# Attention's chunk matmuls contracted over 128 rows, 32 of them zeros, in place of 96

### Which function is being tuned?

```python
def _attn_ref(q, k, v, a_re, a_im):
    B, H, S, D = q.shape                      # 4, 8, 768, 48
    mag = np.sqrt(a_re * a_re + a_im * a_im)
    scale = np.minimum(mag, 0.999) / (mag + 1e-06)
    a_re_n, a_im_n = (a_re * scale, a_im * scale)
    ...
    for t in range(S):
        ar, ai = (a_re_n[:, :, t, :, None], a_im_n[:, :, t, :, None])
        new_re = ar * S_re - ai * S_im
        new_im = ar * S_im + ai * S_re
        kv = np.einsum('bhd,bhe->bhde', k[:, :, t], v[:, :, t])
        S_re, S_im = (new_re + kv, new_im)
        y[:, :, t] = np.einsum('bhd,bhde->bhe', q[:, :, t], S_re)
    return y.astype(np.float32)

def reference(**kwargs):
    attn_out = _attn_ref(**attn_kwargs)
    x = np.ascontiguousarray(attn_out.transpose(0, 2, 1, 3)).reshape(B * S, H * D)
    x = _moe_ref(x=x, **moe_kwargs)           # top-1 expert of each row
    return _moe2_ref(x=x, **moe2_kwargs)      # top-2 experts of each row
```

### What was edited?

The tiles `QT`, `KT`, `V`, `P`, `KN` and `Z` get 128 partitions; the 32 added ones hold zeros. VectorE clears those of `V`, `P` and `KN` at the start and those of `Z` with its clearing before each unit; those of `QT` and `KT` are filled by two DMAs from the cleared part of `V`, behind the first loads. The matmuls of `S`, `Y` and `W` then read all 128 partitions; the columns and counts stay as they were.

```diff
@@ -70,8 +70,9 @@
         E = room[:, 0:2 * C * D].rearrange("p (x c d) -> p x c d", x=2, d=D)
         Q = room[:, 2 * C * D:3 * C * D].rearrange("p (c d) -> p c d", d=D)
         K = room[:, 3 * C * D:4 * C * D].rearrange("p (c d) -> p c d", d=D)
-        QT = sb("QT", [W2, 128, C])
-        KT = sb("KT", [W2, 128, C])
+        QT_all = sb("QT", [128, 128, C])
+        KT_all = sb("KT", [128, 128, C])
+        QT, KT = QT_all[0:W2], KT_all[0:W2]
         stage = sb("stage", [128, 2, 2, STJ, W2])
         sq = sb("sq", [128, 2, 2, STJ, D])
         scan_t = sb("scan_t", [128, 2, 2, 2, D])
@@ -92,12 +93,15 @@
 
         YT = [room_sq[:, 2 * DM:2 * DM + HP * C].rearrange("p (h c) -> p h c", c=C),
               GT_room[:].rearrange("p a b -> p (a b)")[:, 0:HP * C].rearrange("p (h c) -> p h c", c=C)]
-        V = sb("V", [C, 2, H, D])
-        P = sb("P", [C, 2, HG, C])
-        KN = sb("KN", [C, H, W2])
+        V_all = sb("V", [128, 2, H, D])
+        P_all = sb("P", [128, 2, HG, C])
+        KN_all = sb("KN", [128, H, W2])
+        V, P, KN = V_all[0:C], P_all[0:C], KN_all[0:C]
+        PAD = slice(C, 128)
         X = sb("X", [W2, H, D])
         XS = sb("XS", [W2, H, D])
-        Z = sb("Z", [W2, UB, H, D])
+        Z_all = sb("Z", [128, UB, H, D])
+        Z = Z_all[0:W2]
         xrow = sb("xrow", [C, 2, DM])
         wg = sb("wg", [128, HP, NE])
 
@@ -137,6 +141,8 @@
         s_p = sem("s_p")
         s_yf = sem("s_yf")
         s_wz = sem("s_wz")
+        s_padz = sem("s_padz")
+        s_pad = sem("s_pad")
         s_x = sem("s_x")
         s_w = sem("s_w")
         s_xs = sem("s_xs")
@@ -246,6 +252,11 @@
             load_qk(0, True, True)
             load_v(0, 0)
             load_gate()
+            zeros = V_all[PAD].rearrange("p a h d -> p (a h d)")
+            sp.wait_ge(s_padz, 3)
+            for to in (QT_all, KT_all):
+                sp.dma_start(to[PAD].rearrange("p b c -> p (b c)").rearrange("p (r x) -> p r x", x=2 * DM),
+                             zeros.unsqueeze(1).to_broadcast([128 - C, 128 * C // (2 * DM), 2 * DM])).then_inc(s_pad, 16)
             for u in range(NU):
                 for gm in range(u * NST, (u + 1) * NST):
                     m = gm - u * NST
@@ -509,6 +520,8 @@
                     dve.tensor_tensor(ei[:, conj:], ei[:, conj:], t1[:, conj:], ALU.mult)
                 dve.tensor_tensor(er, er, t1, ALU.mult).then_inc(s_norm, 1)
 
+            for pad in (V_all, P_all, KN_all):
+                dve.memset(pad[PAD], 0.0).then_inc(s_padz, 1)
             for i in range(NSC):
                 normalise(0, i)
             scan(dve, s_scan_v, 0, D, 0)
@@ -559,7 +572,7 @@
                 dve.wait_ge(s_sc, NST * (u + 1))
                 for buf in YT:
                     dve.memset(buf, 0.0)
-                dve.memset(Z[:], 0.0).then_inc(s_z0, 1)
+                dve.memset(Z_all[:], 0.0).then_inc(s_z0, 1)
 
                 def masked_scores(n):
                     g = u * STEPS + n
@@ -649,7 +662,7 @@
                             pe.wait_ge(s_p, 2 * g - 1 + hf)
                         for i in range(HG):
                             col = column(n, hf * HG + i)
-                            last = pe.matmul(SC[hf][0:C, i * C:(i + 1) * C], KT[:, col, :], QT[:, col, :],
+                            last = pe.matmul(SC[hf][0:C, i * C:(i + 1) * C], KT_all[:, col, :], QT_all[:, col, :],
                                              start=True, stop=True)
                         last.then_inc(s_s, 1)
 
@@ -665,8 +678,8 @@
                             pe.wait_ge(s_p, 2 * g + 1 + h // HG)
                         p, o = divmod(h, 2)
                         to = Y[ODD * o:ODD * o + D, p * C:(p + 1) * C]
-                        pe.matmul(to, V[:, g % 2, h, :], P[:, h // HG, h % HG, :], start=True, stop=False)
-                        last = pe.matmul(to, Z[:, bl, h, :], QT[:, column(n, h), :], start=False, stop=True)
+                        pe.matmul(to, V_all[:, g % 2, h, :], P_all[:, h // HG, h % HG, :], start=True, stop=False)
+                        last = pe.matmul(to, Z_all[:, bl, h, :], QT_all[:, column(n, h), :], start=False, stop=True)
                     last.then_inc(s_y, 1)
                     if n >= STATE_STEPS:
                         pe.wait_ge(s_sum, states(u, STATE_STEPS - 1))
@@ -676,7 +689,7 @@
                     if states(u, n) > 1:
                         pe.wait_ge(s_sum, states(u, n) - 1)
                     for h in range(H):
-                        last = pe.matmul(W[0:W2, h * D:(h + 1) * D], KN[:, h, :], V[:, g % 2, h, :],
+                        last = pe.matmul(W[0:W2, h * D:(h + 1) * D], KN_all[:, h, :], V_all[:, g % 2, h, :],
                                          start=True, stop=True)
                     last.then_inc(s_x, 1)
 
@@ -699,6 +712,7 @@
 
                 if u == 0:
                     pe.wait_ge(s_wg, 32)
+                    pe.wait_ge(s_pad, 32)
                 pe.wait_ge(s_z0, u + 1)
                 pe.wait_ge(s_tf, ring)
                 scores(0)
```

### What did one profiled run look like?

One profiled execution on the slowest core, in us unless ns is written; L12 is line 12 of the kernel. 1 busy time (PEld: TensorE's weight loads), 2 busy tenths in 40 slices (PEclk: granted clock), 3 DMA queues, 4 the chain that ended last, 5 costly groups with the idle time before them and its releaser, 6 DMA issues. The chain is left out here.

```text
span 1609.0 us, 26460 instructions
## 1 busy us (share of the span) xinstructions
PE 1280.2 (80%) x7793; PEld 1163.1 (72%) x7794; DVE 786.9 (49%) x1329; ACT 451.1 (28%) x851; POOL 461.7 (29%) x425
## 2 busy tenths in 40 slices
PE   0005899945789936999999972489999999999997
PEld 0003799943789925899999972469888888889996
DVE  7989688988322265522222243972424424242221
ACT  3007432137111141222323322222222222222221
POOL 2008421029100002332323211043434434243332
PEclk9999555559655557999999986789999999999999
DMA  6002473212573330211011023312232231311110
GB/s 239 0 0 82 145 245 75 58 42 86 162 207 74 71 126 28 81 40 36 31 40 39 16 82 121 118 45 97 98 136 97 93 128 57 126 59 61 51 49 1
DMA packets 105799, 134.40 MB, mean 84 GB/s; under 512 B 60647, under 2 KB 82878, under 8 KB 105233
## 3 DMA queue, kind: packets, MB, share of 16 engines
q1 hardware_dynamic: 90224, 95.83, 18.9%
q0 software_dynamic: 15520, 37.89, 7.4%
HBM read 100.66 MB, written 35.78 MB: 85 GB/s over the span
## 5 line engine op out<-in xcount | busy, mean ns | idle before, releaser
L1023 PE MATMUL G<-WH,hH 128*128 x688 | 239.9, 349 | 9.9 <-DVE hL L1378 9.9
L1007 PE MATMUL G<-WH,xH 128*128 x516 | 216.4, 419 | 27.3 <-DVE xL L1371 10.2
L1023 PE MATMUL G<-WLr,hH 128*128 x688 | 232.6, 338 | 0.0
L1023 PE MATMUL G<-WH,hL 128*128 x688 | 232.6, 338 | 0.0
L1007 PE MATMUL G<-WLr,xH 128*128 x516 | 207.8, 403 | 0.0
L1007 PE MATMUL G<-WH,xL 128*128 x516 | 207.4, 402 | 0.0
L1112 ACT ACTIVATE hH<-TH 128x512 fp32r<-128x512 f32 x172 | 93.5, 596 | 355.2 <-PE TH L1032 355.2
L1117 ACT ACTIVATE room<-G 128x512 f32<-128x512 f32 x172 | 103.0, 599 | 293.6 <-PE G L1007 293.6
L1371 DVE TENSOR_TENSOR xL<-TX,xH 128x384 fp32r<-128x384 f32 x86 | 47.8, 556 | 259.3 <-ACT xH L1107 258.5
L939 POOL DMA_INDIRECT xg<-x,idx x86 | 107.8, 1253 | 225.0 <-PE TX L994 113.1
L1023 PEld LDWEIGHTS G<-WH,hH 128*128 128x128 f32 x688 | 129.3, 188 | 11.8 <-issue 11.7
(11 more groups left out here) (235 smaller groups left out, 2254.9 us busy)
## 6 DMA issues: line engine op xcount, KB each, us to landing
WL<-in_moe_w_dram SPq DMA_DIRECT2D x26, 1536.0 KB, 6.6
k_scaled<-stage SPq DMA_DIRECT2D x32, 288.0 KB, 2.1
KN<-k_scaled SPq DMA_DIRECT2D x28, 288.0 KB, 3.8
WL<-in_a_re_dram SPq DMA_DIRECT2D x16, 288.0 KB, 4.7
WL<-in_a_im_dram SPq DMA_DIRECT2D x16, 288.0 KB, 5.6
WL<-in_q_dram SPq DMA_DIRECT2D x2, 2304.0 KB, 12.0
WL<-in_k_dram SPq DMA_DIRECT2D x2, 2304.0 KB, 14.4
V<-in_v_dram SPq DMA_DIRECT2D x32, 144.0 KB, 3.7
```

The costliest lines, as they stand in the source:

```text
L1007: m = pe.matmul(G1[j][:], x[:, k * 128:(k + 1) * 128], w[:, bass.ds(slot, 1), at], start=(n == 0), stop=(n == 3 * KD - 1))
L1023: m = pe.matmul(G2[:, 0:DM], x[:, k * 128:(k + 1) * 128], w[:, bass.ds(slot, 1), at], start=(n == 0), stop=(n == 3 * KF - 1))
```

### How long did it take before?

| | |
|---|---|
| time, median of 3 runs | 1609.94 us (1608.23 to 1611.08) |
| the profiled execution's own time | 1610.86 us |
| its span in the profile | 1609.0 us |
| TensorE matmul busy | 1280.2 us, 80% of the span |
| VectorE busy | 786.9 us, 49% |
| mean granted TensorE clock | 0.849 of full speed |

### What did the forecast say?

The prediction took half-clock TensorE as the limit where the change acts; 30 us from the second unit plus 12 from the first made 42, less 7 gave 35 us, about 1575 us, range 1556 to 1611.

### Faster or slower?

Run time went down by 2.3%.

The changed kernel takes 1573.03 us (1572.30 to 1574.39) against 1610.51 us of before in the same comparison: a ratio of 0.977, with a 95% interval of 0.9755 to 0.9785, or 37.5 us less. The profiled execution took 1572.83 us, with a span of 1570.9 us.

The account below looks back on a forecast made before the run.

Parts of the forecast that it names:

- The clock would rise with the rows: Attention steps: rows a matmul occupies may raise TensorE's clock from 0.50, as transposes of 128 rows had 0.92 half busy.
- The rival: Attention steps: clock follows streamed columns or elapsed idle gaps, stays at 0.50; time stays 1610 us; chance of no change 0.29.
- rows are not the whole rule: Near 413 us: the scores, 96 rows deep, ran fast for a while, so something besides rows also counts.
- Zero rows add no time to a matmul: S, Y and W: 32 zero rows are added, no matmul removed; W takes 1.56 us at full clock, against 2.80.
- In the second unit a step would shrink to about 7.3 us: Second unit: steps of 10.0 us shrink to the next limit, the one KN buffer, with W starts 7.3 us apart.
- Some 11 steps without heavy weight loads: Second unit: some 11 steps without heavy weight loads each gain 2.7 us, 30 us together.
- First unit, 12 us of the 18.6 that VectorE waited for TensorE: First unit: VectorE limits soon; of its 18.6 us of waits for TensorE, 12 us are counted as gain.
- 7 us taken off for stretches in which the clock falls back: Attention steps: 7 us are subtracted from the 42 us sum because the clock falls back during KN waits.
- Everything behind the attention would only move earlier: After the attention: everything should only move earlier; no further gain or loss is counted there.

### Why was the prediction right?

The main cause of the outcome is the granted TensorE clock. With 96 rows the attention's steps run at a clock of 0.50 to 0.57 of full speed, mostly at the lower level of 1.2 GHz, though in the later ones TensorE is busy throughout (87.74 of 88 us at 0.50). With 32 zero rows more, the same matmuls with the same columns run at a mean clock of 0.68 to 0.91 in the second unit's steps and 0.74 in the first's, and the kernel goes from 1610.51 to 1573.03 us. With the larger tiles, the clears and the fills left in and only the matmuls put back to 96 rows, it took 1612.06 us at a clock of 0.50, so it is the rows that bring the gain. By what rule the chip counts them is not shown.

The forecast of 35 us less came close to the measured 37.5 partly by luck. The mechanism was right, but the sum counted four quiet steps too many, left out what the end of the unit gained, and took off 7 us that were for the most part not lost; these errors nearly cancel.

- **The clock would rise with the rows, since the transposes of 128 rows had it at 0.92 when half busy: right.** This was read from a contrast of two stretches of one trace, which differ in more than rows, and the run with 96 rows on the padded tiles is what shows it. The contrast was also less firm than it looked: over the 60 us of these transposes the clock was 0.89 in the kernel before, 0.78 in the changed kernel and 0.77 in the kernel before with its keys loaded once. The Trainium skill, "TensorE: Matmul & The Clock Gate", section "Part 1: The HAM clock gate", says that the clock follows how busy the engine has been of late. The trace of before does not bear that out by busy time alone: 87.74 us busy in 88 us, at 0.50.
- **The rival, that the clock follows streamed columns or idle gaps and not rows: not borne out.** The columns stayed the same, and the clock rose. With KN, the tile of a chunk's keys, loaded only once, the 96-row kernel had no gaps (busy 80.00 of 80 us) and stayed at 0.50, while the changed kernel, busy 52.27 of 61 us, had 0.91. That rows are not the whole rule was right as well: behind the transposes matmuls of 96 rows ran at 0.96 (410 to 421 us of the trace of before; the rows named there show W alone, but the scores at 414.40 us too took 1.56 us where later ones take 2.85), and matmuls nearly all of 128 rows that kept TensorE busy for 10.00 of 10 us ran at 0.50 (455 to 465 us of that of after).
- **Zero rows add no time to a matmul: right.** At full clock the 16 passes of W, the matmul of a chunk's state, take 1.56 us with 96 rows in the trace of before and 1.56 us with 128 in that of after. Their 16 weight loads take 1.43 us with either (start, us, engine, line, idle before):

```profile
413.00 1.43 PEld L679 LDWEIGHTS W<-V,KN 96*96 96x96 f32 x16
```

```profile
465.35 1.43 PEld L692 LDWEIGHTS W<-V,KN 128*96 128x96 f32 x16 [0.23 <-issue]
```

The same page of the Trainium skill, section "LDWEIGHTS (loading the stationary operand)", says that a weight load takes its time by columns and not by rows; these two rows agree.
- **In the second unit a step would shrink to about 7.3 us, set by the reload of the one KN buffer, and not to half: right.** Six of seven quiet steps went from 10.07 to 7.1 to 7.3 us, and five of the seven end with a wait of 1.6 to 1.8 us for KN. With KN loaded only once (the later steps then use the first chunk's keys) the step was 5.41 us, the clock 0.98 and the kernel 1551.75 us, so the reload held back up to another 21 us, directly and through the clock that falls behind its gaps. On 96 rows that edit gave 1605.47 us at a clock of 0.50.
- **"Some 11 steps without heavy weight loads" at 2.7 us each, 30 us: right in the price of a step, wrong in their number.** Seven quiet steps, from the seventh W to the fourteenth, gave 18.9 us, 2.7 each. The step before them gave nothing: TensorE was busy all through it, with 128 rows, but at 0.50. The five from the first W to the sixth gave 0.2 us: there the expert weights are loaded, the DMA engines moved 237 GB/s before and after, and the kernel took 55 us for them though the clock rose from 0.57 to 0.69; TensorE waits for the load of V there (13.2 us in all in place of 8.1). What the sum did not list made up for most of it: the end of the attention, whose last two steps need no KN, gave 7.8 us, and the start of the unit 1.4. The unit gave 28.4 us by these events.
- **First unit, 12 us of the 18.6 that VectorE waited for TensorE: right.** The decays of the second unit were ready 11.3 us sooner. In the same 174 us VectorE now waits 4.1 us for W and 3.5 us for Y, in place of 12.9 and 5.7.
- **7 us taken off for stretches in which the clock falls back: right in kind, too large.** It does fall back behind waits for KN, to 0.57 from 482 to 486 us and to 0.62 from 494 to 503 us, and one quiet step takes 8.34 us for it. But the seven steps took 51.59 us, and seven of the forecast 7.3 are 51.1; what it cost in the first unit was not separated. Without the 7 us the sum was 42; the events gave 39.6.
- **Everything behind the attention would only move earlier: right within 1.5 us.** 39.6 us were gained up to the first expert transposes, 38.1 at the end.

### What carries over to other kernels?

Read TensorE's busy share and its granted clock together: a stretch that is busy throughout at 0.50 may have much of its time to give (here a step of 10.07 us came down to 5.41 once nothing else held it). Zero rows up to 128 in the contraction are then a cheap thing to try: here they cost the matmul nothing, and the pads alone at most some 0.3% of the kernel. Before counting the gain, look for the wait that ends last at the faster pace; here a single buffer, hidden at 10 us a step, set 7.2 us at once. Leave out of the sum the steps that wait for transfers beside heavy loads: with the DMA engines 0.79 busy they gave 0.2 of 55 us.

### What did the hardware show that I had not expected?

Not all rows, nor all matmuls, are needed for most of the gain. With 112 rows the kernel took 1579.60 us; with 128 rows in Y alone 1579.98 us, in the scores and states alone 1580.47 us. In all three the clock was 0.83 to 0.85 in the quiet steps, against 0.91 with all and 0.50 with none. The added rows hold nothing but zeros, and the clock rose all the same; rows with other contents were not tried. And 128 rows do not bring the clock up at once: once it had fallen, TensorE was busy for 10.00 of 10 us at 0.50 with them.
